# A linear-attention, expert and max-MLP kernel: attention rows by one product, the token list by comparisons of six tiles, and half of the own sums added on GpSimd

**Profiler page.** One profiled execution on the slowest core, in us unless ns is written; L12 is line 12 of the kernel. 1 busy time (PEld: TensorE's weight loads), 2 busy tenths in 40 slices (PEclk: granted clock), 3 DMA queues, 4 the chain that ended last, 5 costly groups with the idle time before them and its releaser, 6 DMA issues.

```text
span 739.4 us, 12962 instructions
## 1 busy us (share of the span) xinstructions
PE 706.0 (95%) x4870; PEld 634.1 (86%) x4870; DVE 409.4 (55%) x607; ACT 280.6 (38%) x589; POOL 131.9 (18%) x141
## 2 busy tenths in 40 slices
PE   6899999996799999999999999999999999999995
PEld 6788888885699999999999988888988988889875
DVE  7799999998666666554554545324233243242331
ACT  3355555566366565454354443112022021120110
POOL 5545344530522210000000000010100200201102
PEclk9899999998899999999999999999999999999998
DMA  9967767831575754432433400010000100100001
GB/s 182 206 144 147 148 145 153 205 74 35 151 229 171 214 162 128 138 119 86 128 115 98 128 22 1 1 42 1 21 23 1 43 1 1 43 1 22 23 0 43
DMA packets 148679, 66.44 MB, mean 90 GB/s; under 512 B 119560, under 2 KB 146320, under 8 KB 148624
## 3 DMA queue, kind: packets, MB, share of 16 engines
q1 hardware_dynamic: 131024, 51.13, 27.1%
q0 software_dynamic: 3072, 9.54, 4.1%
q10 hardware_dynamic: 14528, 5.03, 2.6%
HBM read 56.14 MB, written 9.54 MB: 89 GB/s over the span
## 4 chain that ended last, share of the span: by engine, by line
PE 88%; DVE 4%; issue 2%; SPq 2%; DMA 1%; POOL 1%; ACT 0%; DVEq 0%; POOLq 0%
PE bank L1429 13%; PE bank L1431 13%; PE bank L1430 13%; PE score_banks L1429 7%; PE score_banks L1431 7%; PE score_banks L1430 7%; PE turn_banks L1429 3%; PE turn_banks L1431 3%; PE turn_banks L1430 3%; PE bank L1518 3%; PE bank L1552 2%; PE score_banks L1476 2%; PE turn_banks L1463 2%; PE bank L1534 2%; PE bank L1548 2%
## 5 line engine op out<-in xcount | busy, mean ns | idle before, releaser
L672 POOL DMA_INDIRECT out_dram<-o_put,slot_tok x24 | 25.2, 1050 | 438.8 <-DVE o_put L1399 438.8
L1429 PE MATMUL bank<-hh,w2h 128*128 128x432 f32 x192 | 68.9, 359 | 0.0
L1430 PE MATMUL bank<-hl,w2h 128*128 128x432 f32 x192 | 68.7, 358 | 0.0
L1431 PE MATMUL bank<-hh,w2l 128*128 128x432 f32 x192 | 68.7, 358 | 0.0
L1350 DVE SCALAR_TENSOR_TENSOR hl<-score_banks,hh 128x432 fp32r<-128x432 f32 x48 | 29.2, 608 | 65.9 <-ACT hh L883 65.0
L934 ACT CAST gh<-g 128x512 fp32r<-128x512 f32 x36 | 22.4, 621 | 106.7 <-PE bank L1431 60.7
L1429 PE MATMUL score_banks<-xh,w1h 128*128 128x432 f32 x144 | 52.8, 366 | 0.3 <-issue 0.3
L883 ACT ACTIVATE hh<-score_banks 128x432 fp32r<-128x432 f32 x48 | 25.5, 532 | 71.6 <-PE score_banks L1431 71.6
L1430 PE MATMUL score_banks<-xl,w1h 128*128 128x432 f32 x144 | 51.5, 358 | 0.0
L1431 PE MATMUL score_banks<-xh,w1l 128*128 128x432 f32 x144 | 51.5, 358 | 0.0
L1429 PE MATMUL bank<-moh,gh 128*128 128x384 f32 x144 | 48.7, 338 | 0.9 <-DVE gl L1417 0.9
(11 more groups left out here) (230 smaller groups left out, 1758.7 us busy)
## 6 DMA issues: line engine op xcount, KB each, us to landing
w_raw<-in_moe_w_dram SPq DMA_DIRECT2D x77, 384.0 KB
raw_w<-in_w_dram SPq DMA_DIRECT2D x32, 144.0 KB, 3.0
raw_r<-in_r_dram SPq DMA_DIRECT2D x32, 144.0 KB, 3.4
vals<-in_v_dram SPq DMA_DIRECT2D x32, 144.0 KB, 2.7
x_tokens<-x_rows ACTq DMA_DIRECT2D x32, 144.0 KB, 2.8
raw_k<-in_k_dram SPq DMA_DIRECT2D x30, 144.0 KB, 3.5
w_raw<-in_moe_w_out_dram SPq DMA_DIRECT2D x3, 384.0 KB
w_more<-in_moe_w_dram SPq DMA_DIRECT2D x2, 384.0 KB
```

Source lines behind the costliest of these rows:

```text
L672: pool.indirect_dma_start(out=out, out_offset=bass.IndirectOffsetOnAxis(ap=slot_tok[:, n:n + 1], axis=0), in_=o_put[:, n % SB, :], in_offs ...
L1429: pe.matmul(dst, sh, mh_, start=first, stop=False)
L1430: pe.matmul(dst, sh, ml_, start=False, stop=False)
L1431: return pe.matmul(dst, sl_, mh_, start=False, stop=last)
```

**Starting point.**

| | us |
|---|---|
| median of 3 runs | 740.86 (740.39 to 743.51) |
| the profiled execution | 741.24 |
| its span, first to last instruction | 739.4 |
| TensorE busy | 706.0 (95%) |
| VectorE busy | 409.4 (55%) |
| ScalarE busy | 280.6 (38%) |
| GpSimd busy | 131.9 (18%) |

**Computes.**

```python
# 1. linear attention: batch 4, 8 heads, 768 steps, 48 wide
for t in range(S):
    cur = einsum('bhd,bhe->bhde', u[None] * kt, vt)
    y[:, :, t] = einsum('bhd,bhde->bhe', rt, state + cur)
    state = wt[:, :, :, None] * state + einsum('bhd,bhe->bhde', kt, vt)
x = y.transpose(0, 2, 1, 3).reshape(3072, 384)
# 2. one of 8 experts for each token, by the largest logit
logits = xn @ en.T / tau                 # x and embeddings of unit length
expert_idx = argmax(logits, axis=1)
out[mask] = gate_w[mask, None] * (relu(x[mask] @ w1[e]) @ w2[e])
# 3. max MLP
h = maximum(maximum(x @ w1, x @ w2), x @ w3)
return h @ w_out
```

**Patch.** The diff touches seven things. The rows of a half come from three products with `to_rows`, a permutation of 96 columns and the 8 embedding columns next to each other, in place of three transposes and three narrow products. GpSimd adds the upper 24 of the 48 own products to the lower, and VectorE sums rows of 24; that sum stands behind the keys' product in VectorE's order, no longer ahead of it. The search for experts is split over three rounds. In the list the token number moves from the low to the high factor; VectorE compares six tiles with one operation, ScalarE alternates its two operations, one cast is dropped, and TensorE takes VectorE's tiles in three groups and ScalarE's last. SyncE waits for the fourth gather before it loads the rest of the first expert's weights.

```diff
             def own_times_u(n):
-                pool.tensor_tensor(out=both, in0=both,
-                                   in1=u_row[:, 2 * p:2 * p + 2, 0:D].unsqueeze(1).broadcast_to([P, CH, 2, D]),
-                                   op=ALU.mult).then_inc(own_prod, 1)
+                after(pool.tensor_tensor(out=both, in0=both,
+                                         in1=u_row[:, 2 * p:2 * p + 2, 0:D].unsqueeze(1).broadcast_to([P, CH, 2, D]),
+                                         op=ALU.mult))
+                pool.tensor_tensor(out=rku[:, n % 2, :, 0:D // 2], in0=rku[:, n % 2, :, 0:D // 2],
+                                   in1=rku[:, n % 2, :, D // 2:], op=ALU.add).then_inc(own_prod, 1)
...
-                dve.tensor_reduce(out=own[:, n % 2].rearrange("q c h -> q (c h)"), in_=rku[:, n % 2], axis=AX, op=ALU.add
+                dve.tensor_reduce(out=own[:, n % 2].rearrange("q c h -> q (c h)"), in_=rku[:, n % 2, :, 0:D // 2], axis=AX, op=ALU.add
                                   ).then_inc(own_sum, 1)
...
                 mask(n, 0)
+                if n + 1 < ALL:
+                    keys_of(n + 1)
+                else:
+                    low_chunk(0, 1)
                 if n == 0:
                     own_of(0)
                 elif n + 1 < ALL:
                     own_of(n + 1)
-                if n + 1 < ALL:
-                    keys_of(n + 1)
-                else:
-                    low_chunk(0, 1)
                 mask(n, 1)
...
-                if n > PAIRS and n % PAIRS == 1:
-                    largest_of(n // PAIRS - 1, after)
-                if n > PAIRS and n % PAIRS == 2:
-                    first_of(n // PAIRS - 1, after, hot_ready)
+                if n > PAIRS and n % PAIRS:
+                    find_experts(n // PAIRS - 1, n % PAIRS)
...
                 for c in range(HALF):
-                    ins = pe.transpose(dst[:, c * P:(c + 1) * P], x_cols[:, h, c], ident[:, :])
-                if n + 1 < ALL:
-                    for c in range(HALF):
-                        at = HALF * P + c * E
-                        ins = pe.matmul(dst[:, at:at + E], x_cols[:, h, c], emb_cols[:, h, p, :], start=True, stop=True)
+                    if n + 1 < ALL:
+                        ins = pe.matmul(bank[7][:, c * (PW + E):(c + 1) * (PW + E)], x_cols[:, h, c],
+                                        to_rows[:, h, p, :], start=True, stop=True)
+                    else:
+                        ins = pe.matmul(bank[7 if h == 0 else 3][:, c * PW:(c + 1) * PW], x_cols[:, h, c],
+                                        to_rows[:, h, p, 0:PW], start=True, stop=True)
                 ins.then_inc(x_turned, 1)
...
+            for x in range(2):
+                for i in range(2):
+                    rows = slice(64 * (i ^ x), 64 * (i ^ x) + D)
+                    act.copy(to_rows[rows, x, :, D * i:D * (i + 1)],
+                             ident[rows, rows].unsqueeze(1).broadcast_to([D, PAIRS, D])).then_inc(emb_ready, 1)
...
-            dve.tensor_scalar(minus_tok[:, :], tok_no[:, :], -1.0, None, ALU.mult).then_inc(minus_ok, 1)
-            dve.tensor_tensor(high_hot[:, :, :], high[:, :].unsqueeze(2).broadcast_to([P, NT, NT]),
-                              iota_high[:, :].unsqueeze(1).broadcast_to([P, NT, NT]), ALU.is_equal).then_inc(placed, 1)
+            after(dve.tensor_tensor(high_hot[:, :, :], high[:, :].unsqueeze(2).broadcast_to([P, NT, NT]),
+                                    iota_high[:, :].unsqueeze(1).broadcast_to([P, NT, NT]), ALU.is_equal))
+            dve.tensor_tensor(high_tok[:, :, :], high_hot[:, :, :], tok_no[:, :].unsqueeze(2).broadcast_to([P, NT, NT]),
+                              ALU.mult).then_inc(placed, 1)
             dve.wait_ge(parted, 1)
-            for m in range(NT - BY_ACT):
-                dve.tensor_scalar(low_tok[:, m, :], iota_low[:, :], low[:, m:m + 1], tok_no[:, m:m + 1],
-                                  ALU.is_equal, ALU.mult).then_inc(low_made, 1)
+            for x in range(GROUPS):
+                some = slice(BY_DVE * x, BY_DVE * (x + 1))
+                dve.tensor_tensor(low_hot[:, some, :], low[:, some].unsqueeze(2).broadcast_to([P, BY_DVE, P]),
+                                  iota_low[:, :].unsqueeze(1).broadcast_to([P, BY_DVE, P]), ALU.is_equal
+                                  ).then_inc(low_made, 1)
...
+            for x in range(GROUPS):
+                pe.wait_ge(low_made, x + 1)
+                for m in range(BY_DVE * x, BY_DVE * (x + 1)):
+                    pe.matmul(bank[0][:, 0:NT], low_hot[:, m, :], high_tok[:, m, :], start=(m == 0), stop=False)
+            for m in range(NT - BY_ACT, NT):
+                pe.wait_ge(late_made, m - NT + BY_ACT + 1)
+                ins = pe.matmul(bank[0][:, 0:NT], low_hot[:, m, :], high_tok[:, m, :], start=False, stop=(m == NT - 1))
...
+            sp.wait_ge(gathered[(reach(0) - 1) % XG], 16)
             for i in range(PEEL):
                 slot(i, i < SWITCH)
```

More of the change, by code:

```diff
@@ L49, in linear_attention_moe_max_mlp @@
     LIMS = (N + SLOT - 1) // SLOT
-    TOKEN_0 = 1024
-    BY_ACT = 6
-    assert N - TOKEN_0 <= 2048 and TOKEN_0 <= 2048 and P * (NT - BY_ACT) >= TOKEN_0
+    TOKEN_0 = N // 2
+    BY_ACT, GROUPS = 6, 3
+    BY_DVE = (NT - BY_ACT) // GROUPS
+    assert TOKEN_0 <= 2048 and GROUPS * BY_DVE + BY_ACT == NT
     KD = DM // P
@@ L139, in linear_attention_moe_max_mlp @@
     x_rows = sb("x_rows", [P, XR, HALF, PW])
-    emb_cols = sb("emb_cols", [P, 2, PAIRS, E])
+    to_rows = sb("to_rows", [P, 2, PAIRS, PW + E])
     squares = sb("squares", [E, DM])
@@ L779, in _ @@
                 rows = slice(64 * i, 64 * i + D)
-                act.copy(emb_cols[rows, :, :, :], bank[7][rows, 0:2 * PAIRS * E].rearrange(
+                act.copy(to_rows[rows, :, :, PW:], bank[7][rows, 0:2 * PAIRS * E].rearrange(
                     "q (x p e) -> q x p e", x=2, p=PAIRS)).then_inc(emb_ready, 1)
@@ L819, in _ @@
                                ).then_inc(apart, 1)
-            for x in range(BY_ACT):
-                m = NT - BY_ACT + x
-                act.wait_ge(apart, x + 1)
-                act.wait_ge(minus_ok, 1)
-                act.activation(low_tok[:, m, :], distance[:, x, :], ACT.Relu, bias=tok_no[:, m:m + 1],
-                               scale=minus_tok[:, m:m + 1]).then_inc(late_made, 1)
+                if x:
+                    act.wait_ge(apart, x)
+                    act.activation(low_hot[:, m - 1, :], distance[:, x - 1, :], ACT.Relu, bias=1.0, scale=-1.0
+                                   ).then_inc(late_made, 1)
+            act.wait_ge(apart, BY_ACT)
+            act.activation(low_hot[:, NT - 1, :], distance[:, BY_ACT - 1, :], ACT.Relu, bias=1.0, scale=-1.0
+                           ).then_inc(late_made, 1)
             def high_m(i, x):
@@ L961, in _ @@
             mark(dve.memset(fore_set[:, :, :], 0.0))
-            dve.memset(emb_cols[:, :, :, :].rearrange("q x p e -> q (x p e)"), 0.0).then_inc(rows_clear, 1)
+            dve.memset(to_rows[:, :, :, :].rearrange("q x p e -> q (x p e)"), 0.0).then_inc(rows_clear, 1)
             mark(dve.memset(score[:, 0].rearrange("q c i t -> q (c i t)"), 0.0))
@@ L1064, in largest_of, with find_experts @@
                                         best[:, :].unsqueeze(2).broadcast_to([P, CH, E]), ALU.is_equal))
+            def find_experts(b, part):
+                rows = slice(CH * b, CH * (b + 1))
+                settle()
+                if part == 1:
+                    dve.wait_ge(dots_ok, b + 1)
+                    mark(dve.tensor_reduce(out=best[:, :], in_=dots[:, rows, :], axis=AX, op=ALU.max))
+                elif part == 2:
+                    after(dve.tensor_tensor(maxed[:, :, :], dots[:, rows, :],
+                                            best[:, :].unsqueeze(2).broadcast_to([P, CH, E]), ALU.is_equal))
+                    mark(dve.tensor_tensor(maxed[:, :, :], maxed[:, :, :],
+                                           expert_no[:, :].unsqueeze(1).broadcast_to([P, CH, E]), ALU.mult))
+                else:
+                    after(dve.tensor_reduce(out=lead[:, :], in_=maxed[:, :, :], axis=AX, op=ALU.min))
+                    dve.tensor_tensor(hot[:, :, rows], lead[:, :].unsqueeze(1).broadcast_to([P, E, CH]),
+                                      expert_no[:, :].unsqueeze(2).broadcast_to([P, E, CH]), ALU.is_equal
+                                      ).then_inc(hot_ready, 1)
             def add_last_dots():
@@ L1559, in dots_of_last @@
                     at = (HALF * h + c) * E
-                    ins = pe.matmul(bank[2][:, at:at + E], x_cols[:, h, c], emb_cols[:, h, PAIRS - 1, :],
+                    ins = pe.matmul(bank[2][:, at:at + E], x_cols[:, h, c], to_rows[:, h, PAIRS - 1, PW:],
                                     start=True, stop=True)
```

39 lines of the change are left out of this document (14 added, 25 removed).

**Forecast.** TensorE, with VectorE nearly as full, bounds the attention rounds. Attention -4.9, list -1.2 and gathers -2.2 sum to -8.3 on 741.24 us: 732.9 profiled, 732.5 median; range 728.5 to 737.3.

**Outcome.** Faster: a run takes 1.1% less time than it did.

The kernel before ran at 741.23 us (median of 4 runs, 740.39 to 743.51), the changed one at 732.89 us (median of 4, 732.74 to 734.03): ratio 0.9886, interval 0.9862 to 0.9911, faster by 8.3 us. The profiled execution took 732.94 us with a span of 731.0 us; before it was 741.24 and 739.4. So the forecast of 732.9 for a profiled execution and 732.5 for the median holds to 0.4 us. Whether its terms hold is another question: two of them are off by more than that, in opposite directions.

The account below looks back on a forecast made before the run.

Parts of the forecast that it names:

- Rows: Row products on TensorE: six instructions with 104 columns take 0.60, saving 0.30 for each of two calls a round.
- Rival (d): Slower: the 104-column row product can't hide its loads or streams at a quarter of transpose rate; 744.3 us, chance 0.07.
- Rounds: Attention rounds between carries: TensorE's and VectorE's loops come out equal, 9.25 in place of 9.73; twelve intervals give -5.8.
- The lock: Shared SBUF port: VectorE's scan stands still while GpSimd's addition runs, losing about 0.15 a round.
- Rival (a): The scan escapes GpSimd's addition: rounds 9.12, finding experts free, start loses less; about 729.3 us, chance 0.13.
- (e): VectorE, not TensorE, closes the round and only the shorter sum counts; about 736 us, chance 0.14 shared with another rival.
- Find steps: Expert search split over three rounds shifts GpSimd against the scan: 1.1 per batch, +0.75 for two batches.
- The start: Before the first carry: two additions lengthen GpSimd's chain by 1.7 and delay the first state, +1.75.
- The first interval: Between the first two carries, where the keys wait for TensorE: -0.6.
- The last two intervals: Last two intervals between carries, without decays to turn and without GpSimd: -0.5 each.
- List and gathers: List sooner by fewer, larger comparisons, -1.2; last of four gathers sooner as SyncE delays weight loads, -2.2.
- rival (b): Gathers don't come earlier, or late weights stall ScalarE and the first slot: 2 to 3 back, 735 us, chance 0.12.

Follow-up runs that it names:

- e1: Changed kernel, but GpSimd adds nothing and VectorE sums all 48 products of a row, still behind the keys' product; 733.07 us, ratio 0.9868.
- e3: Changed kernel with rows made as before, by three transposes and three 8-column products per half; 738.71 us, ratio 0.996.
- e6: Changed kernel with the own sum ahead of the keys' product in every round, GpSimd's additions kept; 731.4 us, ratio 0.9882.
- e9: Changed kernel without GpSimd's addition for the first three products, and with the first own sum ahead of the keys in round 0 alone; 731.46 us, ratio 0.9882.
- e2: Changed kernel, but for the first three products GpSimd adds nothing and VectorE sums all 48; 732.48 us, ratio 0.9865.
- e13: Kernel of e9 with 36 unread bf16 products on TensorE in the idle gap ahead of the first state's mixing; 729.83 us, ratio 0.9852.
- e4: Changed kernel without SyncE's wait for the fourth gather, so the two weight loads go out as before; 736.5 us, ratio 0.9929.
- e10: Changed kernel with each part of the expert search moved from behind the receptances to behind the first mask; 736.34 us, ratio 0.9949.
- e12: Kernel of e9 with GpSimd's addition moved behind the wait for the prefix scan, ahead of the diagonal; 729.68 us, ratio 0.9846.
- e8: Changed kernel with row products streaming 56 of 104 columns, first head left out, so only times count; 734.73 us, one run.

**Why the prediction was right, step by step.**

By stretches of the profiled execution (us, after minus before), with the forecast's term:

| stretch | forecast | measured | how |
|---|---|---|---|
| to the first carry | +1.75 | +2.01 | 25.65 to 27.66 |
| first interval | -0.6 | -1.73 | 12.50 to 10.77 |
| twelve intervals | -5.8 + 0.75 | -5.21 | 118.12 to 112.91 |
| last two intervals | -1.0 | -0.43 | 16.64 to 16.21 |
| last carry to the flag's last step | 0 | +0.31 | 2.62 to 2.93 |
| flag to the list | -1.2 | -1.24 | 12.15 to 10.91 |
| first gather's issue to the slot | -2.2 | -2.20 | 10.88 to 8.68 |
| the rest | 0 | +0.09 | slots |
| sum | -8.3 | -8.4 | 739.4 to 731.0 |

**Rows.** 0.60 was forecast, 0.65 measured, the upper of the two near bounds (0.66). The second call of a round, for which the working has 0.75, took 0.84. TensorE's loop is 9.20 rather than 9.12. Rival (d) falls: 0.108 an instruction against the 0.16 from which it decides. The page "TensorE: Matmul & The Clock Gate" of the Trainium skill, section "Terms", on which it leaned, calls the transpose mode four times faster for FP32; worked out from that as an estimate, 104 columns would have cost 0.36. That estimate doesn't hold here: the two instructions together took 0.217, twice one transpose of 128 columns (0.11).

**Rounds.** 9.25 forecast, 9.24 measured in the plain rounds, and by the mechanism named: both loops equal within 0.05. The lock took 0.06 to 0.07 from the scan there, where I had 0.15, and the row product's extra made up for that. e1 (9.46) and e3 (9.73) bear out that neither edit alone gives all of it. Sums (0.44), additions (0.80) and their place behind the keys were as forecast. Rival (a) is out (scans of 1.83 to 1.94 nearly everywhere; at 92.46 the scan did start first), and so is (e): e3 shows that the shorter sum brings nothing without the row product.

**Find steps.** Over the twelve intervals plain rounds would give -5.9 (0.49 each), so what stands beside the plain rounds costs 0.67 more than before, +0.75 forecast. The parts are not those of the working. The find steps cost 0.72 in the first batch and 1.11 in the second, where the kernel before has 0.70 in each (the working reads 0.72 from the earlier trace rows, which give 0.69): +0.43, for which 1.1 in both batches was taken. Three rounds of 9.74 to 9.75, with scans of 2.34 to 2.36, carry it. Another +0.21 comes from the three rounds of 9.31 in which GpSimd adds dots, which the working had at nothing: they took 9.72 to 9.73 before, as long as plain ones, and now have scans of 1.90 to 1.91. I missed one place: in the last round the third step (0.19 and 0.21 at 168.57) stands on VectorE ahead of the flag, whose last step comes 0.31 later after the carry, and the list waits for that.

**The start.** +1.75 forecast, 1.74 counted from the first prefix scan. Number and reason were right: with the order as before, the two additions cost 1.71 (e6 against e9). What the prediction didn't see is a second cause behind them. It priced the move of the sum behind the keys in the rounds, and not in round 0, where GpSimd's chain hangs on that sum; this alone costs 0.93 (e2), is hidden as long as the additions are there, and shows when they go.

**The first interval.** The largest miss, -1.73 for -0.6. I took its length for work and halved gains. In the kernel before TensorE ran 6.8 us of it at the lower clock, in the changed one 3.4. e13 shows that the idle time of TensorE ahead of it belongs to this: with the gap filled the clock doesn't fall and 1.6 us are saved. But the shorter stretch isn't shown to be the change's doing. e4 and e10 are the changed kernel up to here, with the same idle time of TensorE (4.61 and 4.60) ahead of the first state's mixing; the lower level ended at about 32.0 in e4 and 34.8 in e10, 3.4 and 6.8 us long, and the first interval took 10.44 and 12.01. Their last stretches with a lower clock, e4 first:

```profile
32.00:33.00 1.00, 1.00 (x10) 0.78 (x9) 0.62 (x1) 0.00 (x0) 1.00 (x2) 0.85 0.98 190
```

```profile
34.00:35.00 1.00, 1.00 (x8) 0.99 (x6) 0.00 (x0) 0.75 (x2) 0.92 (x2) 0.59 1.00 190
```

e9 and e12, which differ only in when one addition of GpSimd runs, show the same spread (idle 2.59 and 2.60, lower level 3.4 and 6.8 us, 11.06 and 12.00). Where the lower level is as long as in the kernel before, the term is -0.5 (12.01 for 12.50), close to the -0.6 forecast. By this comparison over one microsecond of the -1.73 is the luck of the profiled execution; one trace of each kernel can't fix the size more closely.

**The last two intervals.** -0.43 for -1.0. In the first of the two (9.33 to 9.14) VectorE is in the way: TensorE waits 0.76 for a mask ahead of turning the receptances at 158.83 (0.45 before). With the sum ahead of the keys (e6) the wait is 0.42 and the interval 8.80, so the sum's new place costs 0.34 there. In the second (7.31 to 7.07) only the row product counts: with transposes (e3) it is 7.32, in all other runs 7.05 to 7.07, so the term is 0.25 and not 0.5.

**List and gathers.** Both terms hold. The three comparisons took 2.69 (2.64 forecast). Behind the gathers ScalarE did wait 2.41 for the late weights and VectorE 2.64, the danger of rival (b), but TensorE never waited for it and the rest is only 0.09 longer; in the profiled execution of e4 the 2.2 are gone with the wait.

The two misses of over half a microsecond (-1.1 and +0.6) and the flag (+0.3) cancel for the most part, and the largest of them lies in how long the clock stayed low in one execution. The total is closer than the steps deserve.

**What to carry to other kernels.**

Where two engines close a round at nearly the same length, shorten both, and check which idle time a new operation really falls into: an idle slot of VectorE beside a running GpSimd operation is worth nothing for an operation with two SBUF inputs, and a delay that must happen is best placed ahead of a wait (the suffix scan in e12), not behind the last one. An operation moved in a loop must be priced again in the loop's first and last round, where its consumers differ. If TensorE idles for some us and the work behind it shows a granted clock of 0.50, fill the gap with products that nobody reads and measure again. Before a difference behind such a gap is put down to an edit, compare how long the granted clock was low in both executions. Two causes that delay the same start can hide each other: take them out one by one, in both orders.

**What the runs showed of the hardware that I had not expected.**

- The exclusion isn't in proportion to size: 48 elements took 0.95 and 1.44 instead of 0.20 and 0.21 (e10), and a 0.80 addition took 2.25 when the scan was 0.12 ahead of it.
- A diagonal selection with one SBUF input held up a scan by 0.45 (e12).
- Two instructions of an f32 product with a 128x128 load cost 0.19 with 8 columns, 0.203 with 56 and 0.217 with 104: nearly nothing is saved by fewer columns (e8).
- 2.6 us of idle time at the start of the rounds were followed by 3.4 us at the lower clock, and 36 products of 0.06 each removed them and saved 1.6 (e13).
- After the same code and the same idle time the lower clock lasted 3.4 us in one execution and 6.8 in another (e4, e10), and behind an idle time of 2.0 it fell once and once not (e10).
